# Dense weights read and split after the experts instead of during attention; r and k counted apart from v; gate scores of the last chunk spread

## What was changed

- The reads of `w_in` and `w_out` leave the attention chunks. SyncE issues them, in eight parts each, behind its expert loop.
- ScalarE makes all 16 rounded pieces of `w_in` after its expert loop, and VectorE all 16 rests: six ahead of the dense stage, ten inside its first block. GpSimd makes none. ScalarE waits for `w_out` in the first step of the first block.
- The first expert's weights are read in chunks 1 to 3 (w1) and 1 to 4 (w2), one part each.
- r and k get a semaphore of their own, v another. r and k of the next chunk are loaded once TensorE has transposed r and GpSimd has multiplied r by k; v is loaded behind the store of the rows, as before. In the first chunk r and k of the next batch go ahead of v.
- In the last chunk the gate scores of batches 0 and 1 are computed in the step of batch 2 and those of batch 2 in the step of batch 3; those of batch 3 go to another PSUM bank and ahead of the counting of the first three.

```diff
@@ -40,10 +40,10 @@
 ROUND = (4, 8, 12)
 SHIFT = 4
 RT_SHIFTED, RT_CHOICE, RT_SUMS, RT_TOTAL, RT_PICKED, RT_ALL = 3, 7, 8, 12, 13, 18
-C_WIN, C_W1, C_W2 = (1, 2), 3, 4
-WI_PARTS, W2_PARTS = 2 * B, B
-WO_ROWS = (0, 6, 11, 16)
-POOL_LO = 8
+C_W1, C_W2 = (1, 2, 3), (1, 2, 3, 4)
+W2_PARTS = len(C_W2)
+W_PARTS = 8
+LO_FIRST = 6
 SETS = 3
 LATE = 3
 GW = 32
@@ -102,6 +102,7 @@
         p_chain = piece_of_L(E * (B + 1))
         p_bestp = piece_of_L(B)
         p_first = piece_of_L(B * E).rearrange("p (b e) -> p b e", b=B)
+        p_logit2 = p_kT[:, 0:2 * B * E].rearrange("p (b e) -> p b e", b=B)
         p_countA = p_A[:, 0, 0:(B + 1) * E].rearrange("p (b e) -> p b e", b=B + 1)
         p_countB = p_A[:, 1, 0:(B + 1) * E].rearrange("p (b e) -> p b e", b=B + 1)
         by_head = p_X.rearrange("p (h e) -> p h e", h=H)[:, :, 0:HD]
@@ -235,7 +236,8 @@
 
 
         s_zero, s_cst, s_par, s_w, s_wk, s_k0, s_tab, s_tabT, s_dve = (sem(x) for x in ("s_zero", "s_cst", "s_par", "s_w", "s_wk", "s_k0", "s_tab", "s_tabT", "s_dve"))
-        s_in = [sem(f"s_in{b}") for b in range(B)]
+        s_rkin = [sem(f"s_rkin{b}") for b in range(B)]
+        s_vin = [sem(f"s_vin{b}") for b in range(B)]
         s_st = [sem(f"s_st{b}") for b in range(B)]
         s_slots = [sem(f"s_slots{i}") for i in range(SETS)]
         (s_kdec, s_rk, s_ruk, s_rtr, s_ktr, s_rT, s_kT, s_A, s_Aev, s_P, s_state, s_Yst, s_Y, s_c, s_diag, s_xT, s_X, s_rows, s_L, s_LT, s_lt,
@@ -244,8 +246,7 @@
                              "s_Y", "s_c", "s_diag", "s_xT", "s_X", "s_rows", "s_L", "s_LT", "s_lt", "s_seed", "s_u", "s_uT", "s_uall"))
         s_rt, s_exp, s_count, s_plan, s_slot, s_tok, s_id, s_empty, s_const, s_direct, s_base = (
             sem(x) for x in ("s_rt", "s_exp", "s_count", "s_plan", "s_slot", "s_tok", "s_id", "s_empty", "s_const", "s_direct", "s_base"))
-        s_wi, s_wo, s_wihi, s_wilo, s_wilo2, s_wohi, s_wolo = (
-            sem(x) for x in ("s_wi", "s_wo", "s_wihi", "s_wilo", "s_wilo2", "s_wohi", "s_wolo"))
+        s_wi, s_wo, s_wihi, s_wilo, s_wohi, s_wolo = (sem(x) for x in ("s_wi", "s_wo", "s_wihi", "s_wilo", "s_wohi", "s_wolo"))
         s_raw2, s_w1hi, s_w1lo, s_w2hi, s_w2lo, s_ids = (
             sem(x) for x in ("s_raw2", "s_w1hi", "s_w1lo", "s_w2hi", "s_w2lo", "s_ids"))
         s_m0 = [sem(f"s_m0{t}") for t in range(BT)]
@@ -296,43 +297,51 @@
 
         @block.sync
         def _(eng):
-            def load(b, c):
-                eng.dma_start(r_in[b][:, :, 0:HD], rows(r, b, c)).then_inc(s_in[b], 16)
-                for src, dst in ((k, k_in), (v, v_in)):
-                    eng.dma_start(dst[b][:, :].rearrange("s (h d) -> s h d", h=H), rows(src, b, c)).then_inc(s_in[b], 16)
+            def load_rk(b, c):
+                eng.dma_start(r_in[b][:, :, 0:HD], rows(r, b, c)).then_inc(s_rkin[b], 16)
+                eng.dma_start(k_in[b][:, :].rearrange("s (h d) -> s h d", h=H), rows(k, b, c)).then_inc(s_rkin[b], 16)
+
+            def load_v(b, c):
+                eng.dma_start(v_in[b][:, :].rearrange("s (h d) -> s h d", h=H), rows(v, b, c)).then_inc(s_vin[b], 16)
 
             def store(b, c):
-                n = c * B + b
-                eng.wait_ge(s_rows, n + 1)
+                eng.wait_ge(s_rows, c * B + b + 1)
                 eng.dma_start(x_rows(b, c), y_sb[b][:, :]).then_inc(s_st[b], 16)
 
             eng.wait_ge(s_cst, 2)
             wv = w.rearrange("(q two) d -> two d q", two=2)
             for o in range(2):
                 eng.dma_start(decay[HALF * o:HALF * o + HD, :], wv[o], allow_slow_non_contiguous=True).then_inc(s_w, 16)
-            for b in range(B):
-                load(b, 0)
+            load_rk(0, 0)
+            for b in range(1, B):
+                load_rk(b, 0)
+                load_v(b - 1, 0)
+            load_v(B - 1, 0)
             eng.wait_ge(s_tok, 2)
             eng.dma_start(slots_by_p, nowhere[:, :, :]).then_inc(s_empty, 16)
-            wi_dram = w_in.rearrange("(k p) f -> p k f", p=P)
-            wo_dram = w_out.rearrange("(g p) n -> p g n", p=P)
+            w2_first = w2[0].rearrange("(g p) n -> p g n", p=P)
             for c in range(NC):
                 for b in range(B):
-                    store(b, c)
+                    n = c * B + b
                     if c < NC - 1:
-                        load(b, c + 1)
-                    if c in C_WIN:
-                        part = C_WIN.index(c) * B + b
-                        own = slice(part * F2 // WI_PARTS, (part + 1) * F2 // WI_PARTS)
-                        eng.dma_start(wi_raw[:, :, own], wi_dram[:, :, own]).then_inc(s_wi, 16)
-                    if c == C_W1 and b < KC:
-                        eng.dma_start(raw1[:, b, :], w1[0, b * P:(b + 1) * P, :]).then_inc(s_raw1[b], 16)
-                    if c == C_W2:
-                        own = slice(b * G1 // W2_PARTS, (b + 1) * G1 // W2_PARTS)
-                        eng.dma_start(raw2[:, own, :], w2[0].rearrange("(g p) n -> p g n", p=P)[:, own, :]).then_inc(s_raw2, 16)
-                    if c == NC - 1 and b < len(WO_ROWS) - 1:
-                        own = slice(WO_ROWS[b], WO_ROWS[b + 1])
-                        eng.dma_start(wo_raw[:, own, :], wo_dram[:, own, :]).then_inc(s_wo, 16)
+                        eng.wait_ge(s_rtr, n + 1)
+                        eng.wait_ge(s_rk, n + 1)
+                        if n == 0:
+                            eng.wait_ge(s_k0, 1)
+                        load_rk(b, c + 1)
+                    if n:
+                        b0, c0 = (b - 1) % B, c - (b == 0)
+                        store(b0, c0)
+                        if c0 < NC - 1:
+                            load_v(b0, c0 + 1)
+                    if c in C_W1 and b == 0:
+                        kc = C_W1.index(c)
+                        eng.dma_start(raw1[:, kc, :], w1[0, kc * P:(kc + 1) * P, :]).then_inc(s_raw1[kc], 16)
+                    if c in C_W2 and b == 2:
+                        part = C_W2.index(c)
+                        own_g = slice(part * G1 // W2_PARTS, (part + 1) * G1 // W2_PARTS)
+                        eng.dma_start(raw2[:, own_g, :], w2_first[:, own_g, :]).then_inc(s_raw2, 16)
+            store(B - 1, NC - 1)
             for done in s_slots:
                 eng.wait_ge(done, 16 * B * NC // SETS)
             eng.dma_start(who[0][:, :, :], slots_by_p[:, 0:TH, :]).then_inc(s_who0, 16)
@@ -355,6 +364,14 @@
 
             expert_loop(eng, experts)
 
+            wi_dram = w_in.rearrange("(k p) f -> p k f", p=P)
+            wo_dram = w_out.rearrange("(g p) n -> p g n", p=P)
+            for part in range(W_PARTS):
+                own_f = slice(part * F2 // W_PARTS, (part + 1) * F2 // W_PARTS)
+                eng.dma_start(wi_raw[:, :, own_f], wi_dram[:, :, own_f]).then_inc(s_wi, 16)
+            for part in range(W_PARTS):
+                own_g = slice(part * G2 // W_PARTS, (part + 1) * G2 // W_PARTS)
+                eng.dma_start(wo_raw[:, own_g, :], wo_dram[:, own_g, :]).then_inc(s_wo, 16)
             eng.wait_ge(s_moe, 1)
 
             def load_m(blk):
@@ -409,7 +426,7 @@
             def step(b, c, first=False):
                 n, i = c * B + b, b % 2
                 k3 = k_in[b][:, :].rearrange("s (h d) -> s h d", h=H)
-                eng.wait_ge(s_in[b], 48 * (c + 1))
+                eng.wait_ge(s_rkin[b], 32 * (c + 1))
                 if not first:
                     if isinstance(c, int) and c == 0:
                         eng.wait_ge(s_wk, 1)
@@ -489,15 +506,9 @@
                 fetch(i)
 
             def step(j, m, i):
-                first = isinstance(j, int) and j == 0
                 with eng.If(n_tiles > j):
                     with eng.If(n_tiles > j + 1):
                         gather(j + 1, m + i, 1 - i)
-                    if first:
-                        for f in range(POOL_LO):
-                            piece = slice(f * P, (f + 1) * P)
-                            eng.wait_ge(s_wihi, f + 1)
-                            eng.tensor_tensor(wi_lo[:, :, piece], wi_raw[:, :, piece], wi_hi[:, :, piece].bitcast(F32), ALU.subtract).then_inc(s_wilo, 1)
                     wait(eng, s_sc[i], 16 * TH * m)
                     eng.sem_inc(s_pass, 1)
                     eng.tensor_copy(whom[i][:, :], who[i][:, :, 0]).then_inc(s_ids, 1)
@@ -612,15 +623,10 @@
 
             def incoming(j, m, i):
 
-                first = isinstance(j, int) and j == 0
                 wait(eng, s_h, G1 * j)
                 for kc in range(KC):
                     eng.wait_ge(s_raw1[kc], 16 * (j + 1))
                     eng.activation(w1_hi[:, kc, :], raw1[:, kc, :], ACT.Copy).then_inc(s_w1hi, 1)
-                if first:
-                    eng.wait_ge(s_wi, 16 * WI_PARTS)
-                    for f in range(POOL_LO):
-                        win_hi(f)
                 for t in range(TH):
                     eng.wait_ge(s_gT, TH * j + t + 1)
```

(40 more changed lines are left out.)

## What the kernel has to compute

```python
# attention: B, H, S, D = 4, 8, 768, 48
for t in range(S):
    cur = einsum('bhd,bhe->bhde', u * k[t], v[t])
    y[t] = einsum('bhd,bhde->bhe', r[t], state + cur)
    state = w * state + einsum('bhd,bhe->bhde', k[t], v[t])

# experts: 3072 rows of 384, 8 experts, width 1024
do_compute = x @ w_skip > 0
e_idx = argmax(x @ w_gate);  gate_w = softmax(x @ w_gate)[e_idx]
h = maximum(x @ w1[e], 0.0)
x = x + gate_w * (h @ w2[e])          # rows with do_compute; the others stay

# dense: w_in 384 x 2048, w_out 2048 x 384
h = x @ w_in
g = h * clip(h + 3.0, 0.0, 6.0) / 6.0
out = g @ w_out
```

## The kernel as it stood

| | us |
|---|---|
| median of 3 runs | 745.64 (745.42 to 747.71) |
| profiled execution, its own time | 752.28 |
| its span | 750.5 |
| attention and routing | 0 to about 168 |
| experts | about 168 to 326 |
| dense | about 328 to 750 |
| TensorE busy | 698.2 (93%) |
| VectorE, ScalarE, GpSimd busy | 379.7, 322.7, 148.9 |
| mean granted TensorE clock | 0.978 |

### Its profile

How to read it: one execution, slowest core, us unless ns; L and a number is a source line. 1 busy time by engine, 2 the same in 40 slices (tenths; PEclk the granted TensorE clock), 3 DMA queues, 4 the chain that set the end, 5 groups by cost and what they waited for, 6 DMA issues and landing times.

```text
span 750.5 us, 13606 instructions
## 1 busy us (share of the span) xinstructions
PE 698.2 (93%) x5091; PEld 636.5 (85%) x5091; DVE 379.7 (51%) x725; ACT 322.7 (43%) x701; POOL 148.9 (20%) x196
## 2 busy tenths in 40 slices
PE   5998899854999999959999999999999999999997
PEld 3887788653999999948999989999989998998996
DVE  4576677555777777635444333333343343333332
ACT  3766666625555555424443323333233332333222
POOL 7456665647222222110000000000000000000000
PEclk9999999986999999979999999999999999999999
DMA  9688797843566565330002000200020020001001
GB/s 137 124 172 185 178 234 153 225 131 125 191 206 202 198 199 199 99 93 8 1 1 84 1 1 1 84 1 1 1 84 1 1 85 1 0 1 43 1 0 43
DMA packets 106904, 65.56 MB, mean 87 GB/s; under 512 B 79858, under 2 KB 102676, under 8 KB 106848
## 3 DMA queue, kind: packets, MB, share of 16 engines
q1 hardware_dynamic: 102784, 60.18, 30.0%
q0 software_dynamic: 2816, 4.60, 2.0%
q10 hardware_dynamic: 1248, 0.02, 0.1%
HBM read 53.69 MB, written 12.80 MB: 89 GB/s over the span
## 4 chain that ended last, share of the span: by engine, by line
PE 86%; ACT 5%; issue 3%; DMA 2%; DVE 2%; another core or an unknown queue 1%; POOL 1%; SPq 0%; POOLq 0%; DVEq 0%; ACTq 0%
PE bank_A L822 8%; PE bank_A L823 8%; PE bank_A L821 8%; PE bank_L L821 4%; PE bank_L L823 4%; PE bank_L L822 4%; PE bank_P L823 4%; PE bank_P L821 4%; PE bank_P L822 4%; PE bank_A L763 4%; PE bank_kT L822 3%; PE bank_kT L823 3%; PE bank_kT L821 3%; ACT bank_A L547 3%; PE bank_YT L823 3%; PE bank_YT L822 3%
## 5 line engine op out<-in xcount | busy, mean ns | idle before, releaser
L1180 DVE TENSOR_TENSOR g_lo<-g,g_hi 128x512 fp32r<-128x512 f32 x96 | 66.5, 693 | 67.0 <-ACT g_hi L657 67.0
L657 ACT ACTIVATE g_hi<-g 128x512 fp32r<-128x512 f32 x96 | 60.7, 632 | 72.8 <-DVE g L1178 72.8
L1178 DVE SCALAR_TENSOR_TENSOR g<-cut,bank_A 128x512 f32<-128x512 f32 x60 | 41.3, 688 | 95.8 <-ACT cut L654 95.8
L654 ACT ACTIVATE cut<-bank_A 128x512 f32<-128x512 f32 x60 | 35.9, 599 | 102.4 <-PE bank_A L823 101.8
L823 PE MATMUL bank_A<-mT_hi,wi_lo 128*128 128x512 f32 x180 | 71.0, 394 | 0.0
L822 PE MATMUL bank_A<-mT_lo,wi_hi 128*128 128x512 f32 x180 | 70.9, 394 | 0.0
L821 PE MATMUL bank_A<-mT_hi,wi_hi 128*128 128x512 f32 x180 | 70.0, 389 | 0.0
L547 ACT ACTIVATE bank_A<-ident,own 128x128 f32<-128x128 f32 x192 | 59.2, 358 | 10.1 <-DVE own L969 5.8
L1178 DVE SCALAR_TENSOR_TENSOR g<-cut,bank_kT 128x512 f32<-128x512 f32 x36 | 24.8, 688 | 72.1 <-ACT cut L654 72.1
L654 ACT ACTIVATE cut<-bank_kT 128x512 f32<-128x512 f32 x36 | 21.6, 599 | 73.6 <-PE bank_kT L823 73.6
L821 PE MATMUL bank_kT<-mT_hi,wi_hi 128*128 128x512 f32 x108 | 42.7, 396 | 2.2 <-DVE mT_lo L1171 2.2
(11 more groups left out here) (218 smaller groups left out, 1846.9 us busy)
## 6 DMA issues: line engine op xcount, KB each, us to landing
raw<-in_moe_w_dram SPq DMA_DIRECT2D x24, 512.0 KB, 4.7
raw<-in_moe_w_dram SPq DMA_DIRECT2D x7, 1536.0 KB
r_in<-in_r_dram SPq DMA_DIRECT2D x24, 192.0 KB, 3.4
k_in<-in_k_dram SPq DMA_DIRECT2D x24, 192.0 KB, 3.9
v_in<-in_v_dram SPq DMA_DIRECT2D x24, 192.0 KB, 4.1
x_scratch<-y_sb SPq DMA_DIRECT2D x24, 192.0 KB, 2.4
out_dram<-o_sb SPq DMA_DIRECT2D x12, 384.0 KB, 2.8
m_in<-x_scratch SPq DMA_DIRECT2D x5, 768.0 KB, 5.4
```

What stands on the lines that cost most here:

```text
L654: eng.activation(cut[f % 2][:, :], p_H[f % 3][:, :], ACT.Relu, bias=0.5, scale=1.0 / 6.0).then_inc(s_cut, 1)
L657: eng.activation(g_hi[f % 4][:, :], g[f % 2][:, :], ACT.Copy).then_inc(s_ghi, 1)
L1178: eng.scalar_tensor_tensor(g[f % 2][:, :], cut[f % 2][:, :], 1.0, p_H[f % 3][:, :], ALU.min, ALU.mult).then_inc(s_g, 1)
L1180: eng.tensor_tensor(g_lo[f % 4][:, :], g[f % 2][:, :], g_hi[f % 4][:, :].bitcast(F32), ALU.subtract).then_inc(s_glo, 1)
```

## Measured

Faster: a run takes 0.71% less time than it did.

The kernel after takes 740.17 us (739.61 to 742.04, 4 runs) against 745.53 us (744.40 to 747.71, 4 runs): ratio 0.9929, interval 0.9900 to 0.9958, so 5.3 us less. Timed again in a second session the ratio was 0.9927 (0.9913 to 0.9940).

The account below looks back on a forecast made before the run. The prediction took the first loads to bound the start and TensorE's own work the steady attention steps. Its terms, -1.4 - 0.3 - 2.2 + 0.2 = -3.7 us, gave 741.9 us, range 737.5 to 746.0.

Parts of the forecast that it names:

- The border steps stay: Attention, chunk borders: the longer step follows VectorE's routing and GpSimd's scatters, which stay; no gain counted.
- The start gains 1.4 us: First loads: with r and k counted alone, VectorE and GpSimd begin about 1.4 us sooner, not waiting for v.
- Spreading the gate scores gains 0.3 us: Last chunk: spreading TensorE's 2.74 us of scores in one step moves work that remains; 0.3 us less.
- The first expert tile gains 2.2 us: First expert tile: without GpSimd's eight subtractions, which slow a VectorE subtraction to 4.29 us, 2.2 us go.
- The moved reads and roundings are hidden, 0.2 us lost: Entry to dense stage: reads and roundings fit into waits; VectorE's ten late subtractions may lose 0.2 us.
- The way to the other side: Entry to dense stage: late or half-rate reads delay it some 7 us, to 749 us; chance of slower 0.10.

Follow-up runs that it names:

- the repeat: The kernel after, unchanged, timed again beside the kernel with the gate scores put back: 740.49 us, ratio 0.9927.

## Afterwards

### Why the prediction was right, and where its steps were not

The forecast was 741.9 us, 3.7 us less than before; measured were 740.17 us, 5.3 us less (ratio 0.9929, 0.9900 to 0.9958). The time lay in the range and on the side forecast, but what gives most of the gain was not in its sum. The gains it forecast for the start and for the gate scores did not come, and the gain at the borders between chunks, which it had set to nothing, took their place. That these errors nearly cancelled was luck.

**Main cause.** The gain comes from loading and counting r and k apart from v, so that GpSimd's multiplications are done before VectorE routes at the borders between chunks. This part alone, put into the kernel before, took 740.89 us against 747.16 (ratio 0.9913, 0.9889 to 0.9937), at least as much as the whole change. Before, GpSimd waited for v, started its multiplications late, and they ran beside VectorE's routing; single operations there on 4 values per partition took 0.83 and 0.84 us instead of 0.16 and 0.17, until GpSimd's own instruction ended. VectorE's sum of GpSimd's product, which the next step needs, came 2 us later against TensorE's product, ScalarE's diagonal with it, and TensorE waited about 1.1 us at each of four borders (steps of 6.3 to 6.5 us there, and of 6.1 to 6.4 us in the profiles of two other kernels with the same waits, instead of 5.2): 4.3 to 4.9 us by the profiles. The timed 6.5 us are more, within an interval that reaches down to 4.7 us; what the rest is stays open.

How much of this is GpSimd's wait and how much the earlier loads is open too. Made to wait for v again in the kernel after, by one added wait, the time rose to 745.36 us (0.9978 of before, 3.7 us more than the kernel after); but its profile puts 2.0 us of that at the start, where v now lands later, and only 1.2 us at the four borders, whose steps were 6.0, 5.4, 5.4 and 5.2 us.

The Trainium skill has the rule in "SBUF — State Buffer", section "Who interferes with whom": a VectorE instruction in a two-port mode, or with two SBUF inputs beside a GpSimd instruction that reads SBUF, contends for a shared pair of ports, and in a two-port mode the one that issues first holds it for its whole instruction. The trace agrees: a `TENSOR_SCALAR` of 0.16 us lasted 0.83 us, to 76.86 us, and GpSimd's multiplication, which had started first, ended at 76.83. The reduction behind it, which by the same section of the Trainium skill never contends on this chip, took its 0.17 us beside the next multiplication.

**"The border steps stay."** This was the failed step that matters. The prediction took the long border for the work of routing and scatters, which the change keeps, and did not ask why the routing took so long. The rows of 0.83 us and GpSimd's 38.2 us of waits for v (20 to 152 us) were there in the trace. Less traffic is not the cause: with 6.3 MB of reads out of the attention chunks and r, k, v still together, those steps were 6.1 to 6.4 us.

**"The start gains 1.4 us."** It gained nothing: TensorE's first attention product started at 13.99 instead of 14.07 us. GpSimd did start 1.45 us sooner, and met VectorE's tables: a copy took 0.97 us instead of 0.29 and a product of 4 values 0.95 instead of 0.16, so that VectorE reached its sum of GpSimd's product at 10.33 us instead of 10.39. The same collision that the change takes from the borders, it puts at the start. The prediction also took v for what VectorE waited for. Before, VectorE's own multiplication of k waited until 8.78 us for ScalarE's table `w_k`, which the change leaves, and after it VectorE waited only 0.89 us more for GpSimd; so by my estimate from these rows 0.9 us was the most to be had here.

**"Spreading the gate scores gains 0.3 us."** It costs 2.0 to 2.3 us: with them put back the kernel took 738.15 us (0.9900, 0.9886 to 0.9913) against 740.49 (0.9927, 0.9913 to 0.9940). The 1.92 us of scores moved into the step of batch 2, which took 6.9 us instead of 5.2. The step of batch 3 gave nothing back, since the counting now stood behind the scores of batch 3 and VectorE waited 1.92 us for it instead of 0.25. In the first profile of the kernel after the step of batch 2 took 7.6 us: there TensorE was granted its lower clock (1.2 GHz) in the last 1.5 us of it, after the score products, and in the repeat it was not.

**"The first expert tile gains 2.2 us."** The mechanism was right; the size depends on the clock. The 4.29 us subtraction fell to 0.56. From ScalarE's first rounding of the hidden values in this tile to that in the next it took 20.2 us before, 19.3 in the first profile of after, and 18.0 to 18.7 in the five other profiles without GpSimd's subtractions: 0.9 to 2.2 us less. In the first profile of after TensorE was still granted the lower clock (1.2 GHz) for 3.8 us of the tile, against 0.8 us before, and its groups of nine matmuls ran at 1.92 us each instead of 1.08. Timed with the reads left in place the moved splits gave 0.9991 (0.9978 to 1.0005), no difference that can be told.

**"The moved reads and roundings are hidden, 0.2 us lost."** Hidden they are. The reads were issued from 294.84 us on, the roundings ended at 317.1 us, and ScalarE then still waited 6.17 us for the first transposed rows; the dense stage from its fourth step on took 402.2 us in every profile, so the ten late subtractions cost nothing that shows. The way to the other side, reads that queue ahead of the row loads, did not happen.

### What to carry to other kernels

- An engine that is mostly idle can still set the pace by when it works. If small VectorE operations of the same form sometimes take 0.16 and sometimes 0.8 us, look at what GpSimd does beside them, and move GpSimd's work ahead by letting it wait only for what it reads.
- Put what moves between steps against the order of the engine's queue: work added to a full step lengthens it (1.92 us of scores made a step 1.7 us longer), and a result that another engine waits for should not stand behind one that waits itself.
- Time the parts of a change apart. Here one part alone gave at least the whole gain, moving the dense reads and splits alone gave 2.8 us, spreading the gate scores lost 2.0 to 2.3 us, and the kernel without the spread had the lowest time, 738.15 us.

### What was not expected

- The profiled execution of the kernel before had four places where ScalarE started 1.4 to 1.6 us and VectorE 1.0 to 1.3 us behind the end of TensorE's transposes that they wait for, at the same place of four chunks and all beside GpSimd's scatters: about 5.7 us of its 750.5 us span. What causes them is not known. The kernels with the dense part or the splits alone, whose GpSimd waits alike, had none. Whether timed executions have them is open; all of those of before lie below this profiled one (752.28 us). In the session of 29 runs those of before spread over 4.7 us (744.85 to 749.58), the five of the kernel with the scores put back over 0.6 us.
- The stretch at the lower clock that follows TensorE's idle time between the stages differed from profile to profile: at the entry to the dense stage 10.2 us in three (before, after, and with the gate scores put back) and 13.7 us in the other five. From the first issue of the row loads to ScalarE's fourth `cut` it took 19.8 to 20.3 us in the three and 21.1 to 21.9 us in the five. A profile of one execution is thus good to 1 or 2 us only, where a difference is that small.
